# Turning x to token rows: fp32r products of split halves in place of fp32 transposes

## The diff under test

`x_rows` no longer reads `x`. It takes the two halves `xh` and `xl` of the chunk as stationary operands of ordinary fp32r matmuls, with an fp32r copy of the identity (`identr`) as the moving operand of 128 columns; each pair of products accumulates in PSUM, so that a chunk has eight products where it had four transposes. It waits for both halves where it waited for `x`. ScalarE makes `identr` once, in its second step.

```diff
         ident = small.take("ident", [P, P])
+        identr = small.take("identr", [P, P], F32R)
...
+        identr_ready = sem("identr_ready")
...
             def x_rows(i):
 
-                pe.wait_ge(x_stored, i + 1)
+                pe.wait_ge(xh_ready, i + 1)
+                pe.wait_ge(xl_ready, i + 1)
                 if i == 0:
-                    pe.wait_ge(ident_in, 16)
+                    pe.wait_ge(identr_ready, 1)
                 if i >= 1:
                     pe.wait_ge(xn_stored, i)
                 for m in range(DT):
-                    mm = pe.transpose(bank_xn[:, m * P:(m + 1) * P], x[:, m, i * P:(i + 1) * P], ident[:, :])
+                    for part in (xh, xl):
+                        mm = pe.matmul(bank_xn[:, m * P:(m + 1) * P], part[:, i % 2, m * P:(m + 1) * P], identr[:, :],
+                                       start=(part is xh), stop=(part is xl))
                 mm.then_inc(xn_done, 1)
...
                 if i < 2:
                     round_wtheta(2 * i)
                     round_wtheta(2 * i + 1)
+                if i == 1:
+                    act.wait_ge(ident_in, 16)
+                    act.activation(identr[:, :], ident[:, :], ACT.Copy).then_inc(identr_ready, 1)
```

## The computation

```python
def _moe_ref(x, w_theta, w_tok_r, w_tok_i, w_ch):
    theta = x @ w_theta
    cos_t, sin_t = (np.cos(theta), np.sin(theta))
    zr = x * cos_t
    zi = x * sin_t
    yr = np.einsum('ts,bsd->btd', w_tok_r, zr)
    yi = np.einsum('ts,bsd->btd', w_tok_i, zi)
    u = x + yr + yi
    return (u + np.maximum(u @ w_ch, 0.0)).astype(np.float32)
```

## Baseline

| | |
|---|---|
| median of 3 runs | 372.39 us (370.64 to 372.95) |
| the profiled execution | 370.38 us, span 368.6 us |
| TensorE matmuls (PE) busy | 359.8 us, 98% |
| TensorE weight loads (PEld) busy | 336.2 us, 91% |
| VectorE (DVE) / ScalarE (ACT) / GpSimd (POOL) busy | 219.6 / 139.5 / 139.2 us |
| granted TensorE clock | 1.0 throughout |
| the 48 transposes of `x_rows` (L504) | 7.8 us busy, 285 ns mean of one |
| chain that ended last, by engine | PE 89%, issue 4%, POOL 4% |

### One profiled run, no edit

How to read it: one execution, slowest core, us unless ns; L and a number is a source line. 1 busy time by engine, 2 the same in 40 slices (tenths; PEclk the granted TensorE clock), 3 DMA queues, 4 the chain that set the end, 5 groups by cost and what they waited for, 6 DMA issues and landing times.

```text
span 368.6 us, 6127 instructions
## 1 busy us (share of the span) xinstructions
PE 359.8 (98%) x2454; PEld 336.2 (91%) x2454; DVE 219.6 (60%) x314; ACT 139.5 (38%) x227; POOL 139.2 (38%) x102
## 2 busy tenths in 40 slices
PE   6899999999999999999999999999999999999996
PEld 4677777768999999999999998998899999999996
DVE  3847976765759886999746442622551157276514
ACT  1557666568633203454342222363426111102100
POOL 5456975432897880286062500156015000000000
PEclk9999999999999999999999999999999999999999
DMA  8973545610294300033020410014000000000404
GB/s 290 390 260 117 187 157 145 210 78 0 87 316 134 109 0 2 0 116 108 7 85 31 128 43 2 0 52 149 0 3 0 0 2 0 2 0 0 151 21 171
DMA packets 17451, 32.73 MB, mean 89 GB/s; under 512 B 2064, under 2 KB 5776, under 8 KB 17424
## 3 DMA queue, kind: packets, MB, share of 16 engines
q1 hardware_dynamic: 16848, 31.73, 25.7%
q10 hardware_dynamic: 576, 0.63, 0.5%
HBM read 29.20 MB, written 3.15 MB: 88 GB/s over the span
## 4 chain that ended last, share of the span: by engine, by line
PE 89%; issue 4%; POOL 4%; DMA 1%; ACT 1%; DVE 1%; ACTq 0%; POOLq 0%; DVEq 0%
PE bank L546 56%; PE ypair L546 19%; PE bank L517 7%; PE ypair L491 2%; POOL qs L982 2%; PE bank L450 2%; POOL ks L994 1%; PE bank L504 1%; DMA qdec<-in_q_decay 1%; PE ypair L481 1%; PE bank L465 1%; POOL zr L1001 0%; DVE am L816 0%; ACT ring L688 0%; ACT whole L661 0%
## 5 line engine op out<-in xcount | busy, mean ns | idle before, releaser
L546 PE MATMUL bank<-wtok,ring 128*128 128x384 f32 x216 | 39.2, 334 | 0.0
L546 PE MATMUL bank<-wsg_hi,ring 128*128 128x384 f32 x144 | 38.3, 334 | 0.0
L546 PEld LDWEIGHTS bank<-wtok,ring 128*128 128x128 f32 x216 | 37.6, 188 | 0.1
L546 PE MATMUL bank<-aop,ring 128*128 128x384 f32 x198 | 35.4, 334 | 0.0
L834 DVE TENSOR_TENSOR ring<-zr,ring 128x512 fp32r<-128x512 f32 x24 | 31.1, 1324 | 6.3 <-ACT ring L688 5.8
L546 PEld LDWEIGHTS bank<-aop,ring 128*128 128x128 f32 x198 | 34.4, 188 | 0.0
L834 DVE TENSOR_TENSOR ring<-x,ring 128x768 fp32r<-128x768 f32 x16 | 18.1, 1142 | 22.0 <-ACT ring L688 22.0
L688 ACT ACTIVATE ring<-x 128x768 fp32r<-128x768 f32 x16 | 13.4, 845 | 36.1 <-PE bank L546 36.1
L546 PEld LDWEIGHTS bank<-wsg_hi,ring 128*128 128x128 f32 x144 | 26.1, 188 | 0.0
L1001 POOL TENSOR_TENSOR zr<-xn,cos 128x512 f32<-128x512 f32 x12 | 17.4, 1452 | 22.5 <-ACT cos L678 22.5
L546 PE MATMUL bank<-ring,win_hi 128*128 128x384 f32 x96 | 24.4, 334 | 0.0
(11 more groups left out here) (133 smaller groups left out, 872.7 us busy)
## 6 DMA issues: line engine op xcount, KB each, us to landing
q_in<-in_qT SPq DMA_DIRECT2D x12, 256.0 KB, 3.5
kT_in<-in_kT SPq DMA_DIRECT2D x12, 256.0 KB, 4.2
v_in<-in_v SPq DMA_DIRECT2D x12, 256.0 KB, 2.8
outT<-x SPq DMA_DIRECT2D x16, 192.0 KB, 1.9
k_in<-in_k SPq DMA_DIRECT2D x11, 256.0 KB, 4.4
stage<-in_w_tok_rT SPq DMA_DIRECT2D x6, 384.0 KB, 4.6
stage<-in_w_sgT SPq DMA_DIRECT2D x6, 384.0 KB, 2.9
stage<-in_w_in SPq DMA_DIRECT2D x8, 256.0 KB, 2.8
```

Of the source, the lines that this page charges most:

```text
L546: mm = pe.matmul(banks[p.bank0 + n][:, 0:cols], still[a], move[w], start=(k == 0 and j == 0 and (p.name != "tok" or p.fresh)), stop=(k == ...
```

## Expected

The prediction took TensorE to bound the chunk steps: eight products (0.96 us) for four transposes (0.59 us) add 0.37 us a chunk, 4.5 us over 12. 372.4 + 4.5 = 377; it forecast 377.5 us, range 372 to 389.

## Measured

Change in run time: +1.3%.

| | before | after |
|---|---|---|
| median | 371.51 us (370.61 to 372.95, 4 runs) | 376.19 us (375.47 to 377.51, 4 runs) |
| ratio of the times | | 1.0126, interval 1.0074 to 1.0178 |
| span of the profiled execution | 368.6 us | 373.7 us |
| PE busy / PEld busy | 359.8 / 336.2 us | 365.6 / 342.6 us |
| one block of x_rows in the steady steps | 0.58 to 0.59 us | 1.04 us |

The account below looks back on a forecast made before the run.

Parts of the forecast that it names:

- The term that was small by a fifth: x_rows in the chunk steps: eight products at 0.12 us, 0.96 us against 0.59 for four transposes, 0.37 us more a chunk.
- a few tenths: TensorE's waits for other engines: perhaps a few tenths of a us given back there, not subtracted in the forecast.
- the sum's 4.5 us: x_rows over 12 chunks: 0.37 us more a chunk, 4.5 us in all, added to 372.4 to give 377.
- The dearer case: x_rows: narrow fp32r products run near 0.235 us, 1.88 us a chunk, time near 388 us; chance about three in ten.
- The cheap case: x_rows: loads pipeline as well as streaming, 0.06 us a product, 0.48 us a chunk, time 371 us; no separate chance.

## Looking back

### Why the prediction was right, and where its sum was off

- **Where the kernel is bound.** The prediction said that the chunk steps are TensorE's, so that what the turning of x costs goes almost whole into the end. That held. PE was busy for all 20.00 us between 40 and 60 us before and after, at a granted clock of 1.00.
- **The main cause, shown.** The change turns a chunk with eight fp32r products where four fp32 transposes did it, and each product loads 128 new stationary columns, which takes 0.11 us while only 0.06 us of streaming stands beside it (a quarter of the 0.23 us of a 512 column product). In a row of such products the starts lie 0.112 us apart. With 64, 128 or 256 moving columns the price was 0.11, 0.112 and 0.118 us; with 64 stationary columns it fell to 0.06. The prediction had 0.104 us for the load, from two load rows (188 ns for 128 columns, 136 for 64), and 0.12 us a product. The Trainium skill, "TensorE: Matmul & The Clock Gate", section "LDWEIGHTS (loading the stationary operand)", gives a load the time of its columns / 1.2 ns, by which 128 columns are estimated at 107 ns and 64 at 53. This case agrees, with products 112 and 60 ns apart, of which the 60 is also what 128 moving columns take to stream, so that it bounds the load of 64 columns only from above.
- **The number of products, not their type, makes the loss.** With the products of the high half alone, four a chunk, the kernel took 371.56 us, ratio 1.002 (0.9998 to 1.0045), and a block lasted the 0.59 us of the transposes. With the transposes put back under the new waits and with the extra ScalarE copy kept, it took 371.55 us, ratio 1.001 (0.998 to 1.004): waits and copy cost nothing that shows, as predicted.
- **The term that was small by a fifth.** The prediction had 0.96 us for the eight products against 0.59, 0.37 us more a chunk. The block measured 1.04 us, 0.45 more: eight times 0.112 us are 0.90, and some 0.14 us lie at its ends, where full-array products stand beside 64 row matmuls. The prediction took the ends of the old block out with it (the 0.59 us are four times 0.109 and 0.15 us of ends) and put none back; its 0.12 in place of 0.112 us a product made up for less than half of that. Over 12 chunks that is 5.4 us. The last block, with theta products on both sides, lacks the dear ends: 0.84 against 0.44 us.
- **What was given back.** The prediction allowed a few tenths. PE's waits up to 135 us fell from 5.8 to 5.0 us, 0.8 us. The 12 products of theta behind the block took mostly 0.03 to 0.05 us more a chunk, some 0.4 us in all, and why is open. 5.4 - 0.8 + 0.4 = 5.0 us, against 5.1 between the two spans, 4.9 between the lowest times (370.61 and 375.47 us) and 4.7 between the medians. So the sum's 4.5 us came near the measured 4.7 partly by luck: 0.9 us too little for the blocks and nothing for theta stood against 0.8 us given back that weren't subtracted. The forecast of 377.5 lay another 0.6 us above the sum, and 0.9 of the 1.3 us between it and the measured 376.19 is the kernel before, whose median fell from 372.39 to 371.51 us with a fourth run.
- **The dearer case** gave 0.235 us to a narrow fp32r product, and three chances in ten. It is refuted: such a product measured 0.112 us, and with 256 moving columns still only 0.118.
- **The cheap case** (0.06 us a product, 371 us) needed loads that pipeline like streaming. They don't: only one load is ahead. With each narrow product placed behind a 512 column product, the two together still took 0.34 us against 0.23 for the wide one, so the narrow one kept its 0.11.
- **What the trace of before could have told.** The row of four transposes was read as one piece of 0.59 us, or 0.147 us each. Told apart, they stand 0.109 us apart, and 0.15 us belong to the ends of the block, however many products it has. That, and not a cheaper product, is why twice the number costs 1.04 us and not 1.18. The load record of a transpose (141 ns for 128 columns) is shorter than that of an fp32r product (188 ns), and still the two have nearly the same spacing; what sets the 0.109 us of a transpose was not tried.

### What to carry to other kernels

In a row of matmuls that each bring a new stationary block, one costs the larger of its load and its streaming: 0.112 us at 128 moving columns, 0.23 at 512. With fp32r and 128 stationary columns the load is 0.11 us, so up to 256 moving columns come at nearly the same price, and splitting an operand in two doubles it. Price short products by loads, from the difference of two load rows with unlike column counts, not by the 0.23 us of a 512 column product cut to size; and don't look to wide neighbours to hide more than one load. Add the ends of a row once, here 0.15 us, and look at single starts before a block is divided by its number of products. Where one fp32 transpose does the job at 0.109 us, two fp32r products at 0.112 us each lose.

### What the runs showed of the hardware beyond what was expected

- 256 moving columns cost 0.118 us a product against 0.112 for 128 and 0.11 for 64, at 128 stationary columns: the extra streaming is nearly free.
- 16 products of 64 stationary columns (1.11 us) cost about what 8 of 128 do (1.04 us): halving the stationary columns halves the price of a product, to 0.06 us.
- A narrow product behind a wide one starts its successor after 0.06 us, but the successor then takes 0.28 us instead of 0.23: the bare load is only moved in the records (64.53, 64.59, 64.87), and pairs, not single gaps, have to be counted.
- The first steps run in two ways, from one execution to the next. In the profiled executions of the kernels before, after and with the transposes back, the first scores took 1.16 us; in those with the high half alone and with the products between the wide ones 2.08 us, and the outputs of the second chunk began at 16.59 and 16.69 us instead of 14.1 to 14.3, although TensorE's instructions ahead of them are the same. The windows there say a granted clock of 1.00 in both kinds, and why they differ is open. So a span of 371.4 us for the high half alone is 2.4 us of late start above the 369 us that its steps give. These are the two rows, of the kernel before and of the one with the high half alone, on the timeline of PE:

```profile
6.62 1.16 PE L450 MATMUL bank<-qs,kT_in 64*128 64x128 f32 x16 [1.40 <-POOL qs L982]
```
```profile
6.64 2.08 PE L452 MATMUL bank<-qs,kT_in 64*128 64x128 f32 x16 [0.77 <-POOL qs L989]
```

- In the steps between 50 and 79 us the twelve theta products took 2.98 to 3.00 us behind rows of fp32r products of 128 by 128, and 2.94 to 2.96 behind transposes, the kernel with the new waits and the copy among the latter. The type alone doesn't make it: behind fp32r products of 64 or 256 moving or of 64 stationary columns they took 2.94 to 2.95 us. Why is open; it wasn't tried.
